# First group reordered (own place for the third scaled k, second weights split in two parts, state ahead of the rest) and GpSimd's end loop in two levels

## The diff under test

The third chunk's scaled k is written to `kn_2`, which uses the memory of a masked score tile of chunk 2, and waits for the three outputs rather than for the first state sum. The three state sums stand together. The first quarter of the second weights is split into row 0 and rows 1 to 3, with semaphores for the first part; `project(0)` waits for row 0 only and `project(1)` for the rest. On ScalarE the gate columns come before `high_g(0)`, and `load_stage(5)` and the diagonal of chunk 3 move into step 0. On VectorE the scaling for chunk 3, the gates and g tile 0 come earlier, the state updates come after row 0. In the steps `update_state(n)` moves from the start of the third step after the chunk's to within the second. GpSimd's end loop becomes a loop of two parts with four turns each, the part guarded by a condition; the wait for the last write of a turn moves to the start of the next block, and the last write is awaited after the loops.

```diff
+        kn_2 = am_2[0][:].rearrange("a p (x d) -> a (p x) d", x=2)
+        def kn_of(n):
+            return kn_2 if n == 2 else kn[n % 2][:]
 # TensorE, project(t)
+                if t == 0:
+                    pe.wait_ge(s_wout_0_lo, 1)
+                if t == 1 or t < FT and t % 4 == 0 and t > 0:
+                    pe.wait_ge(s_wout_lo, t // 4 + 1)
                 if t < FT and t % 4 == 0:
-                    pe.wait_ge(s_wout_lo, t // 4 + 1)
                     pe.wait_ge(s_wg_lo, t // 4 + 1)
 # TensorE, order
             gates_turned(0)
-            state_sums(0)
-            state_sums(1)
+            for n in range(CPG):
+                state_sums(n)
             for step in range(STEPS):
                 n = BEGUN_AT.get(step)
                 if n is not None:
                     scores(n)
-                if step == 0:
-                    state_sums(2)
 # ScalarE
+            def high_out_first(rows):
+                act.wait_ge(stage_in[2], 16)
+                act.activation(wout_hi[:, rows, 0:DM],
+                               stage[:, 2].rearrange("a (f c) -> a f c", c=DM)[:, rows],
+                               ACT.Copy).then_inc(s_wout_hi if rows.start else s_wout_0_hi, 1)
             out_gates(0)
+            high_gates(0)
             high_g(0)
             scale_h(1)
-            high_out(0)
+            high_out_first(slice(0, 1))
             load_stage(3)
-            high_gates(0)
             high_g(1)
+            high_out_first(slice(1, 4))
             load_stage(4)
-            load_stage(5)
-            set_diag(3, range(H))
             for step in range(STEPS):
 ...
                     scale_h(step + 2)
+                if step == 0:
+                    load_stage(5)
+                    set_diag(3, range(H))
 # VectorE, scale_kn_first(n)
                 if n == 2:
-                    dve.wait_ge(s_sums_done, 1)
-                dve.tensor_tensor(kn[n % 2][:, :, 0:D], ...
+                    dve.wait_ge(s_y_done, CPG)
+                    dve.memset(kn_2[:, :, D:], 0.0)
+                dve.tensor_tensor(kn_of(n)[:, :, 0:D], ...
 # VectorE, order
-            scale_kn_first(0)
-            scale_kn_first(1)
+            for n in range(CPG):
+                scale_kn_first(n)
             low_in_first(1)
+            leaky(0)
+            scale_r(3)
+            scale_k(3)
+            low_gates(0)
+            low_g(0)
 ... (w_state, cum, off, edges, idgate as before)
-            scale_r(3)
-            scale_k(3)
-            leaky(0)
-            low_g(0)
-            scale_kn_first(2)
-            update_state(0)
-            update_state(1)
             leaky(1)
-            low_out(0)
-            low_gates(0)
-            update_state(2)
+            low_out_first(slice(0, 1))
+            for n in range(CPG):
+                update_state(n)
             low_g(1)
             sum_diag(3)
+            low_out_first(slice(1, 4))
             for step in range(STEPS):
-                n = BEGUN_AT.get(step - 3)
-                if n is not None and n < CHUNKS - B:
-                    update_state(n)
 ...
+                n = BEGUN_AT.get(step - 2)
+                if n is not None and n < CHUNKS - B:
+                    update_state(n)
                 if step in (2, 6, 10):
                     low_out((step + 2) // 4)
 # GpSimd (scatter_ahead now counts on s_rows_out too)
-            with pool.Fori(0, (BLOCKS + 1) // UNROLL) as jj:
-                with pool.If(UNROLL * jj < blocks):
-                    for u in range(UNROLL):
-                        j = UNROLL * jj + u
-                        with pool.If(j < blocks):
-                            if u > 0:
-                                pool.wait_ge(s_rows_out, 16 * j)
-                                pool.sem_inc(s_res_free, 1)
 ... (body as below)
-                            if u == UNROLL - 1:
-                                pool.wait_ge(s_rows_out, 16 * (j + 1))
-                                pool.sem_inc(s_res_free, 1)
-            pool.wait_ge(s_rows_out, 16 * blocks)
-            pool.wait_ge(s_rows_a_out, 16 * AHEAD)
+            def put_rows(j, u, turn):
+                pool.wait_ge(s_rows_out, 16 * (j + AHEAD))
+                pool.sem_inc(s_res_free, 1)
+                pool.tensor_copy(put[u % 2][:], id_put[:, ...spot_at(reg, j)...])
+                ... (wait, pick_ids for block j + UNROLL, wait s_res_done j + 1)
+                pool.indirect_dma_start(out=out[:, :], ..., in_=res[u % 2][:], ...).then_inc(s_rows_out, 16)
+                with pool.If(j < blocks - UNROLL):
+                    gather(u, j + UNROLL)
+            turns = (BLOCKS + 1) // UNROLL
+            with pool.Fori(0, 2) as part:
+                with pool.If(turns // 2 * UNROLL * part < blocks):
+                    with pool.Fori(0, turns // 2) as jj:
+                        with pool.If(turns // 2 * UNROLL * part + UNROLL * jj < blocks):
+                            for u in range(UNROLL):
+                                j = turns // 2 * UNROLL * part + UNROLL * jj + u
+                                with pool.If(j < blocks):
+                                    put_rows(j, u, turns // 2 * part + jj)
+            pool.wait_ge(s_rows_out, 16 * (blocks + AHEAD))
```

More of the change, by code:

```diff
@@ L318, in build @@
         s_win_lo = sem("win_lo")
+        s_wout_0_hi = sem("wout_0_hi")
+        s_wout_0_lo = sem("wout_0_lo")
         s_wout_hi = sem("wout_hi")
@@ L373, in build @@
         s_res_a = sem("res_a")
-        s_rows_a_out = sem("rows_a_out")
         s_spots = sem("spots")
@@ L749, in state_sums @@
                         h = 2 * p + q
-                        mm = pe.matmul(sums_in(n)[64 * q:64 * q + 64, D * p:D * p + D], kn[n % 2][:, h, :],
+                        mm = pe.matmul(sums_in(n)[64 * q:64 * q + 64, D * p:D * p + D], kn_of(n)[:, h, :],
                                        v_of(n)[:, D * h:D * h + D], start=True, stop=True)
@@ L1459, in scale_kn_first @@
                 if n == 2:
-                    dve.wait_ge(s_sums_done, 1)
-                dve.tensor_tensor(kn[n % 2][:, :, 0:D], k_of(n).rearrange("a (h d) -> a h d", h=H),
+                    dve.wait_ge(s_y_done, CPG)
+                    dve.memset(kn_2[:, :, D:], 0.0)
+                dve.tensor_tensor(kn_of(n)[:, :, 0:D], k_of(n).rearrange("a (h d) -> a h d", h=H),
                                   w_kn[:, :, 0:D], ALU.mult).then_inc(s_kn_first, 1)
@@ L1486, in low_out, with low_out_first @@
                                   wout_hi[:, rows, 0:DM].bitcast(F32), ALU.subtract).then_inc(s_wout_lo, 1)
+            def low_out_first(rows):
+                dve.wait_ge(s_wout_hi if rows.start else s_wout_0_hi, 1)
+                dve.tensor_tensor(wout_lo[:, rows, 0:DM],
+                                  stage[:, 2].rearrange("a (f c) -> a f c", c=DM)[:, rows],
+                                  wout_hi[:, rows, 0:DM].bitcast(F32), ALU.subtract).then_inc(
+                                      s_wout_lo if rows.start else s_wout_0_lo, 1)
             def low_gates(q):
@@ L1934, in scatter_ahead @@
                     in_=zg_a[i][:], in_offset=None, bounds_check=TOKENS - 1,
-                    oob_is_err=False).then_inc(s_rows_a_out, 16)
+                    oob_is_err=False).then_inc(s_rows_out, 16)
             for G in range(LATE):
@@ L1961, in gather @@
                     in_offset=bass.IndirectOffsetOnAxis(ap=get[u][:, 0:1], axis=0)).then_inc(rows_in[u], 16)
-            pool.sem_inc(s_res_free, 2)
+            pool.sem_inc(s_res_free, 1)
             reg = pool.alloc_register("pool_spot")
@@ L2006, in _ @@
-            pool.wait_ge(s_rows_out, 16 * blocks)
-            pool.wait_ge(s_rows_a_out, 16 * AHEAD)
+            def put_rows(j, u, turn):
+                pool.wait_ge(s_rows_out, 16 * (j + AHEAD))
+                pool.sem_inc(s_res_free, 1)
+                pool.tensor_copy(put[u % 2][:], id_put[:, bass.ds(spot_at(reg, j), 1)]).then_inc(s_ids_put, 1)
+                pool.wait_ge(s_ids_put, j + 1)
+                pool.sem_inc(s_pool_past, 1)
+                with pool.If(j < blocks - UNROLL):
+                    pool.wait_ge(rows_in[u], 16 * (turn + 1))
+                    pool.sem_inc(s_pool_past, 1)
+                    pick_ids(u, spot_at(far, j + UNROLL))
+                pool.wait_ge(s_res_done, j + 1)
+                pool.sem_inc(s_pool_past, 1)
+                pool.indirect_dma_start(
+                    out=out[:, :], out_offset=bass.IndirectOffsetOnAxis(ap=put[u % 2][:, 0:1], axis=0),
+                    in_=res[u % 2][:], in_offset=None, bounds_check=TOKENS - 1,
+                    oob_is_err=False).then_inc(s_rows_out, 16)
+                with pool.If(j < blocks - UNROLL):
+                    gather(u, j + UNROLL)
```

## What the kernel has to compute

```
# 1. decaying attention state, batch 4, heads 8, S 768, D 48
for t in range(S):
    cur = einsum('bhd,bhe->bhde', u * kt, vt)
    y[:, :, t] = einsum('bhd,bhde->bhe', rt, state + cur)
    state = w * state + einsum('bhd,bhe->bhde', kt, vt)
# 2. dense layer, x: 3072 x 384, w_in 384 x 2048, w_out 2048 x 384
h = x @ w_in; g = maximum(0.01 * h, h); x = g @ w_out
# 3. routed layer, 8 experts, 384 -> 1024 -> 384
do_compute = x @ w_skip > 0
e_idx = argmax(x @ w_gate); gate_w = softmax(x @ w_gate)[e_idx]
out = x;  out[do_compute] += gate_w * (relu(x @ w1[e_idx]) @ w2[e_idx])
```

## Where the time went without the edit

| | |
|---|---|
| time, median of 3 | 673.41 us |
| profiled execution | 673.93 us, span 672.2 us |
| TensorE matmul busy | 645.7 us (96%) |
| VectorE busy | 402.0 us (60%) |
| ScalarE busy | 309.4 us (46%) |
| GpSimd busy | 82.6 us (12%) |
| mean granted clock | 0.994 |

### Profiler output for the unedited kernel

How to read it: one execution, slowest core, us unless ns; L and a number is a source line. 1 busy time by engine, 2 the same in 40 slices (tenths; PEclk the granted TensorE clock), 3 DMA queues, 4 the chain that set the end, 5 groups by cost and what they waited for, 6 DMA issues and landing times.

```text
span 672.2 us, 14206 instructions
## 1 busy us (share of the span) xinstructions
PE 645.7 (96%) x4733; PEld 605.8 (90%) x4734; DVE 402.0 (60%) x865; ACT 309.4 (46%) x682; POOL 82.6 (12%) x102
## 2 busy tenths in 40 slices
PE   7889999999999999999999999999999989999992
PEld 6779889999999999999999999999999879889982
DVE  7876666655656475466556545653466835956750
ACT  4465544444344443354334344433346336746740
POOL 4140000100010001001000100010021241233211
PEclk9999999999999999999999999999999999999997
DMA  8936625210422222242114221202406277694300
GB/s 216 292 131 210 210 70 175 73 56 25 139 68 72 69 86 67 64 142 72 44 33 138 72 72 40 67 8 81 185 1 212 83 246 267 208 352 155 120 21 8
DMA packets 39325, 78.09 MB, mean 116 GB/s; under 512 B 9032, under 2 KB 27494, under 8 KB 39216
## 3 DMA queue, kind: packets, MB, share of 16 engines
q1 hardware_dynamic: 34272, 62.96, 30.0%
q10 hardware_dynamic: 2432, 9.76, 4.2%
q0 software_dynamic: 2560, 4.58, 2.2%
HBM read 61.68 MB, written 13.00 MB: 111 GB/s over the span
## 4 chain that ended last, share of the span: by engine, by line
PE 86%; DVE 4%; ACT 3%; DMA 3%; issue 2%; ACTq 0%; POOL 0%; POOLq 0%; SPq 0%; DVEq 0%
PE bank L802 30%; PE bank L822 29%; PE bank L899 7%; PE bank L916 7%; PE bank L667 3%; PE bank L729 3%; DMA const<-in_consts 2%; PE bank L736 2%; PE bank L750 1%; PE bank L907 1%; ACT am L1086 1%; PE bank L856 1%; PE bank L892 1%; ACT wout_hi L1060 0%; DMA zg<-z_rows,get 0%
## 5 line engine op out<-in xcount | busy, mean ns | idle before, releaser
L1432 DVE TENSOR_TENSOR h_sb<-h_sb,bank 128x384 f32<-128x384 f32 x128 | 70.9, 554 | 158.9 <-ACT h_sb L1124 158.9
L1124 ACT ACTIVATE h_sb<-bank 128x384 f32<-128x384 f32 x128 | 62.8, 491 | 221.8 <-PE bank L802 221.5
L802 PE MATMUL bank<-x_hi,win_hi 128*128 128x384 f32 x384 | 135.0, 351 | 1.5 <-DVE win_lo L1477 0.9
L822 PE MATMUL bank<-wout_hi,g_hi 128*128 128x394 f32 x384 | 131.9, 343 | 1.5 <-DVE state L1408 1.5
L822 PE MATMUL bank<-wout_hi,g_lo 128*128 128x394 f32 x384 | 131.2, 342 | 0.0
L822 PE MATMUL bank<-wout_lo,g_hi 128*128 128x394 f32 x384 | 131.1, 341 | 0.0
L802 PE MATMUL bank<-x_hi,win_lo 128*128 128x384 f32 x384 | 129.4, 337 | 0.0
L802 PE MATMUL bank<-x_lo,win_hi 128*128 128x384 f32 x384 | 129.2, 336 | 0.0
L1439 DVE TENSOR_TENSOR g_lo<-h_sb,g_hi 128x384 fp32r<-128x384 f32 x128 | 71.7, 560 | 31.1 <-ACT g_hi L1131 30.1
L1131 ACT ACTIVATE g_hi<-h_sb 128x384 fp32r<-128x384 f32 x128 | 66.7, 521 | 46.1 <-DVE h_sb L1432 44.8
L802 PEld LDWEIGHTS bank<-x_hi,win_hi 128*128 128x128 f32 x384 | 72.1, 188 | 8.8 <-issue 6.3
(11 more groups left out here) (245 smaller groups left out, 890.4 us busy)
## 6 DMA issues: line engine op xcount, KB each, us to landing
raw<-in_experts SPq DMA_DIRECT2D x32, 768.0 KB, 6.2
rkt<-in_rk_t SPq DMA_DIRECT2D x46, 192.0 KB, 3.8
rkn<-in_rk_nat SPq DMA_DIRECT2D x21, 384.0 KB, 4.1
v<-in_v_nat SPq DMA_DIRECT2D x24, 192.0 KB, 3.0
z_rows<-z_sb SPq DMA_DIRECT2D x24, 192.0 KB, 2.9
out<-z_sb SPq DMA_DIRECT2D x24, 192.0 KB, 2.8
stage<-in_win ACTq DMA_DIRECT2D x4, 768.0 KB, 4.3
stage<-in_wout_t ACTq DMA_DIRECT2D x4, 768.0 KB, 6.2
```

The costliest lines, as they stand in the source:

```text
L802: mm = pe.matmul(h_ps[t % 2][:, 0:GT], a[:, kk, cols], b[G % 2][:, kk, :], start=n == 0, stop=n == 3 * KT - 1)
L822: mm = pe.matmul(z_ps[i][:, 0:ZW], a[t % 3][:, tok], b[:, f, :], start=f == 0 and j == 0, stop=f == FT - 1 and j == 2)
L1124: act.activation(h_sb[t % 2][:], h_ps[t % 2][:, 0:GT], ACT.Copy, scale=SLOPE).then_inc(s_h_scaled, 1)
L1432: dve.tensor_tensor(h_sb[t % 2][:], h_sb[t % 2][:], h_ps[t % 2][:, 0:GT], ALU.max).then_inc(s_leaky, 1)
```

## On the chip

New time over old: 0.9924, so faster.

The change takes 667.66 us (median of 7, 666.72 to 669.87) against 673.41 us; the ratio is 0.9924, with a 95% interval of 0.9906 to 0.9941, so 5.1 us (4.0 to 6.3) are gained. The ratio is formed over all runs of both kernels (the kernel before was measured seven times for it, with the same median) and is not the quotient of the two medians, which lie 5.75 us apart. The profiled execution took 666.72 us and its span is 665.0 us, against 673.93 and 672.2 us before.

A forecast was written before the change was run, and what follows sets the result against it. TensorE, 96% busy, was taken as the limit, so gains could come only in the first group and after its last product: 2.2 + 2.4 = 4.6 us off 673.4 gives 668.8 us, range 665.0 to 672.5.

The forecast's parts named there:

- The end: After TensorE's last product: GpSimd passes one empty turn and one empty part while the last write flies; 2.4 us taken off.
- at most 3.4 us could go: End of kernel: VectorE steps through five empty turns from 660.66, write lands at 664.1; gain at most 664.1 - 660.7 us.
- VectorE's own empty turns: End of kernel: VectorE still steps through five empty turns from 660.66 us, which caps the gain at 3.4 us.
- The rival: Loop of blocks: two-level index arithmetic delays every write and gather; with ScalarE's hold, near 677 us; chance of slower 0.04.
- The first group: Start of kernel: TensorE's waits for the third scaled k (0.7 us) and third state update (1.5 us) go, 2.2 us.
- the later waits: First group, after the first projection: TensorE's waits for the masked scores (0.6 us) and win_lo (0.9 us) should stay.
- the same chain: First group: the diagonal, moved behind a load awaiting the rest of the subtraction, is followed by unchanged work some 2 us earlier.
- The strongest way to the other side: ScalarE, held before the diagonal, makes g_hi and next first weights late; index arithmetic delays writes; near 677 us, slower 0.04.

## Afterwards

### Why the prediction was right

The prediction was 668.8 us (665.0 to 672.5), and faster; 667.66 us was measured. The main cause of the gain is at the end of the kernel: the empty turns of GpSimd's loop now pass while the last write is in flight. With GpSimd's new end loop alone the kernel took 669.04 us, ratio 0.9945, 3.7 of the 5.1 us. The sum of the prediction, 4.6 us, was right within 0.5 us, but that closeness is luck: one term was 1.7 us too large, one 1.0 us too small, and one of 1.0 us was left out.

**The end: predicted 2.4 us, measured 3.4 us in the profile.** It was said that GpSimd waits for the last write and only then steps through five empty turns, and that these would now pass while the write flies. That is what happens. With two turns fewer in GpSimd's loop the stretch from the last write's issue to the end fell from 10.65 to 9.41 us: an empty turn costs 0.62 us, five cost 3.1 us. With three turns in the loops of all engines, none of them empty, it was 7.56 us, again 3.1 us less. With only the wait moved the five turns (3.1 us) run against the landing (2.4 us), both counted from the write's issue, and the stretch is 7.99 us; with two levels one turn and one part are left, they are hidden, and it is 7.21 us. The difference 3.1 - 2.4 = 0.7 us is about that between the two, 0.8 us. What is off is the price of an empty turn, which no row gave. The prediction also held that at most 3.4 us could go. That number was met by luck, for its reason was wrong: it said that VectorE's own empty turns would set the end. With the two-level loop on all four engines the stretch stayed at 7.20 us. VectorE is just clear of it: its last sum ends at 656.88 after the change, and five turns at GpSimd's price (an estimate, VectorE's own was not measured) would end at 660.0, the landing being at 657.79 + 2.4 = 660.2 us. The rival, that the two-level arithmetic delays every write, did not show: GpSimd's idle time between the last sum and the write's issue fell from 1.31 to 1.20 us, and from hidden tile 4 to the last product the kernel with the new end loop alone took 617.27 us against 617.25.

Beside this the Trainium skill, Advanced Engine Details and Errata, section Control Flow Timing, gives about 108 ns for a compare and branch. An empty turn has two (an estimate from that page: 0.2 us), and took 0.62 us here. The Trainium skill, Runtime: NRT & Kernel Launch, section Instruction fetch mechanics, says that a taken branch to a target outside the window already fetched stalls the engine; the trace does not bear this out here: it shows no packet of an instruction queue after 600 us, neither before nor after the change. Why an empty turn takes 0.62 us stays open.

**The first group: predicted 2.2 us, measured 0.5 us (-0.2 to 1.1).** With the first group's new order alone the kernel took 672.33 us, ratio 0.9993. The prediction took the waits of one profile, 0.7 us for the third scaled k and 1.5 us for the state, as the price of the old order, and took it for granted that the later waits would stay as they were. Two things were wrong.

- The two waits were the price of a collision. VectorE's k took 1.38 us and its subtraction 2.54 us because GpSimd's multiplies ran at the same time; with GpSimd held back they took 0.55 and 1.75 us, in the old order, and TensorE waited 0.31 us for the state. With nothing changed there, two of five other profiles of the old order also show the k at 0.55 us, the other three at 1.35 to 1.38 us. The stretch from hidden tile 0 to 4 took 17.6 to 19.8 us in the six profiles of the old order (mean 18.9) and 18.0 to 19.5 us in four of the new one (mean 18.5). The profile before, with 19.4 us, was one of the bad draws. The new order does not take the collision away; it moves the copy that makes w_state and four small tables into it, where operations of 0.2 us took 0.9 to 1.1 us, and in one profile of it TensorE waited 1.84 us for the state. Behind that wait its granted clock was 0.50 for 3.4 us, 1.7 us lost; behind the 1.47 us wait of the profile before it stayed at 1.00. So a longer wait here can cost about twice its length.
- The later wait did not stay. The prediction saw that the diagonal of chunk 3 would stand behind a load which waits for the rest of the weights' subtraction, and said that the same chain would follow 2 us earlier. It came hardly earlier at all: counted from TensorE's first product of hidden tile 0, the diagonal began at 12.13 us before and at 11.98 us after. It was ready to begin 1.73 us sooner, but ScalarE was held by the load. TensorE's wait for the masked scores grew from 0.6 to 1.6 us. With the diagonal put ahead of the load it began at 10.18 us, that wait was 0.5 us and the time 665.86 us, ratio 0.9898 and not 0.9924. The strongest way to the other side named this hold of ScalarE, but expected it to make g_hi and the next first weights late; what came late, by 1 us, was the masked scores, while the wait for the next first weights fell from 0.89 to 0.57 us.

On the collision the Trainium skill, GPSIMD Engine Reference, section Specifications, says that GpSimd shares its SBUF interfaces with VectorE, with contention for VectorE instructions that have two SBUF inputs or run in a 2-port mode. The scaled k and the subtraction have two such inputs, and the measured 1.38 against 0.55 us and 2.54 against 1.75 us agree. The copy of w_state, with one input, took 1.08 against 0.25 us; whether it ran in such a mode no trace shows.

**Left out: the later state updates, 1.0 us.** The prediction said that the change could gain only where TensorE stands still at the start and at the end, on the ground of 583.65 busy of 588 us. It named the moved `update_state(n)` nowhere. But the wait list of the kernel before has two waits of 0.6 us of TensorE's score products for a state update of a later chunk, and with that move alone they are gone and the kernel took 671.98 us, ratio 0.9985. A share of 99% busy over 588 us still leaves 4.35 us, nearly the whole gain.

The parts add up: 3.7 + 0.5 + 1.0 = 5.2 us, against 5.1 us for the change; each has an interval of 0.6 to 0.9 us to either side, so the sum agrees within wide bounds only.

### What to carry to other kernels

- A loop of fixed length with skipped turns has a tail of empty turns; don't put the wait for the last transfer before them. Here moving the wait was worth 2.7 us and halving the loop another 0.8 us.
- Before a wait is booked as the price of an order, ask whether the operation waited for was longer than elsewhere in the same trace: 2.54 us for a subtraction that takes 1.76 us in the next steps is a collision, and a new order may only draw another one.
- In an in-order queue, a load that waits for another engine holds all that stands behind it; put the work that is ready ahead of it (about 1.7 us here, by the ratios 0.9924 and 0.9898, whose intervals overlap; 0.7 to 2.6 us over all runs with either order).

### What the runs showed of the hardware

A small VectorE operation on SBUF tiles that starts beside a running GpSimd multiply does not slow down in proportion but ends with it, near enough: 0.17 us became 0.94 us, 0.25 us became 1.08 us, beside multiplies of 1.0 to 1.2 us. An operation that reads a PSUM bank was not slowed. Timeline of the kernel after, where `bank` is such an input:

```profile
28.84 1.02 POOL L1914 TENSOR_TENSOR ruk<-ruk,u_sb 128x384 f32<-128x384 f32 x1
28.92 0.56 DVE L1448 TENSOR_TENSOR h_sb<-h_sb,bank 128x384 f32<-128x384 f32 x1
```

The same operation takes 0.54 to 0.56 us elsewhere in that kernel's first group. It goes the other way too. Timeline of the variant with only the state updates moved:

```profile
29.01 1.75 DVE L1493 TENSOR_TENSOR wout_lo<-stage,wout_hi 128x1536 fp32r<-128x1536 f32 x1
29.06 2.57 POOL L1898 TENSOR_TENSOR ruk<-ruk,u_sb 128x384 f32<-128x384 f32 x1
```

Here VectorE began 0.05 us ahead and kept its 1.75 us, and GpSimd's multiply took 2.57 us and not 1.0. In these profiles the one that came first kept its pace, near enough, and a few tenths of a microsecond decided who that was: in the kernel before GpSimd began 0.14 us ahead of the k, which took 1.38 us, and 0.09 us ahead of the subtraction, which took 2.54 us.

With the last write's landing taken off (2.4 us), 4.8 us of the span follow in which no engine shows work, in every variant that has nothing else there. The Trainium skill, Runtime: NRT & Kernel Launch, section The ~15µs preamble/postamble breakdown, lists 1.5, 1.5 and about 2 us for barriers and resets behind a kernel, an estimate of 5.0 us by that page, near the 4.8 us; no run here took it apart or shows that it is the same work.
